# Routing two tiles at a time, and zeroing most expert slots only where they stay empty

## The diff under test

The route matmul, the transpose of the picks, the choice of an expert and the scans that give membership and rank now handle a pair of tiles (one of each batch) at once. The two tiles lie in different partition groups, 32 apart, and each adds the count that the other left. Placing follows in pairs too. At the start only one of the four zeroing transfers is done, the slots of experts 0 and 1. For experts 2 to 7 the indices of the rows from the expert's count to 256 are computed on DVE during expert 0, two columns of 128 for each expert, and GpSimd writes zeros there by twelve indirect transfers; the SP queue waits for all of them ahead of the load of expert 2's rows. One half of a weight split (unit 2 of expert 0) goes from POOL to DVE, and the order in which POOL takes scatters and splits changes.

```diff
@@ -37,6 +37,8 @@
 PEELED = 3
 LAST_AT = (E - 1) * CAP
 Q = 32
+ROWS = 3 * Q + E
+BOTH = Q + E
 LATE = 4
 SPLIT_FROM = 5
 UNITS_FROM = 6
...
@@ -133,6 +136,11 @@
         p_early = sb("p_early", [P, FIRST])
         p_slot = sb("p_slot", [P, 2])
         early_u = sb("early_u", [P, FIRST], U32)
+        row_in_half = sb("row_in_half", [P, 1])
+        expert_at = sb("expert_at", [P, E])
+        empty_f = sb("empty_f", [P, 2, E])
+        empty_far = sb("empty_far", [P, 2, E])
+        empty_u = sb("empty_u", [P, 2, E], U32)
 
 
         w_raw = sb("w_raw", [P, RING, UNIT])
...
@@ -386,14 +396,10 @@
             sp.wait_ge(zeros_ok, 1)
             sp.wait_ge(warm_ok, 1)
             clear_slots(0)
-            clear_slots(1)
             for t in range(RING, TILES):
                 sp.wait_ge(xT_ok, t - RING + 1)
                 sp.wait_ge(scaled_ok, scaled_by(t - RING))
                 load_tile(t)
-                if t == RING:
-                    clear_slots(2)
-                    clear_slots(3)
                 if 0 <= t - UNITS_FROM < RING:
                     load_unit(0, t - UNITS_FROM)
             sp.wait_ge(lo_ok[0], 2)
@@ -419,6 +425,7 @@
                 for i in range(RING):
                     if i == RING - 1:
                         sp.wait_ge(first.xt, 2 * e + 4)
+                        sp.wait_ge(emptied, 32 * (E - 2))
                         sp.dma_start(x_in[:, :, :], slot_rows[bass.ds(e + 2, 1)].squeeze(0)).then_inc(first.x_in, 16)
                     sp.wait_ge(lo_ok[i], 2 * e + 4)
                     src = (w1 if i < 2 else w2)[bass.ds(e + 2, 1)].squeeze(0)
...
@@ -504,9 +515,9 @@
 
             def scatter(t):
 
-                pool.wait_ge(slot_ok, min(t + 1, TILES - LATE) if t < TILES - LATE else TILES)
+                pool.wait_ge(slot_ok, t // B * B + B if t < TILES - LATE else TILES)
                 if t == 0:
-                    pool.wait_ge(slots_zero, 16 * (SLOTS * DM // (P * UNIT)))
+                    pool.wait_ge(slots_zero, 16)
                 if t == TILES - LATE:
                     for a in range(2):
                         pool.wait_ge(x_in_halves[a], 16)
@@ -531,21 +542,31 @@
 
             for t in range(TILES - 1):
                 scale_qk(t + 1, (t + 1) % RING, (t + 1) % 2)
-                half = t - SPLIT_FROM - 1
-                if t == 4:
-                    scatter(0)
                 if t >= 4:
+                    scatter(t - 4)
+                if t == TILES - 2:
                     scatter(t - 3)
-                if t == TILES - 2:
                     low_late(TILES - 4)
                     low_late(TILES - 3)
-                if half >= 0:
+                half = {6: 0, 8: 1, 9: 2, 10: 3}.get(t)
+                if half is not None:
                     split_lo_half(half // 2, half % 2)
             pool.wait_ge(slot_hot_ok, 1)
             low_late(TILES - 2)
             low_late(TILES - 1)
             for t in range(TILES - LATE, TILES):
                 scatter(t)
+
+            def clear_empty(e):
+
+                for a in range(2):
+                    nc.gpsimd.indirect_dma_start(
+                        x_slots, bass.IndirectOffsetOnAxis(ap=empty_u[:, a, e:e + 1], axis=0), zeros[:, 0:DM], None,
+                        bounds_check=SLOTS - 1, oob_is_err=False).then_inc(emptied, 16)
+
+            pool.wait_ge(empty_ok, 1)
+            for e in range(2, E):
+                clear_empty(e)
 
             pool.wait_ge(routed_ok, 1)
             n_over = pool.snap(pool.value_load(n_over_i[0:1, 0:1], min_val=0, max_val=OVER))
...
@@ -932,55 +957,50 @@
                 nc.vector.tensor_reduce(logit[:, t, :], ps_x[:, :, P:P + E + 1].rearrange("p d e -> p e d"), AX_X,
                                         ALU.add).then_inc(logit_ok, 1)
 
-            def choose(t):
-
-                q = t % 2
-                dve.wait_ge(logit_ok, t + 1)
-                nc.vector.max(top_v[:, q, :], logit[:, t, 0:E])
-                link(nc.vector.tensor_scalar(fresh[:, q, :], logit[:, t, E:E + 1], fresh_below[:, 0:1], None, ALU.is_lt))
-                if t == B - 1:
+            def choose(p):
+
+                t = B * p
+                dve.wait_ge(logit_ok, t + B)
+                for b in range(B):
+                    nc.vector.max(top_v[:, b, :], logit[:, t + b, 0:E])
+                link(nc.vector.tensor_scalar(fresh[:, :], logit[:, t:t + B, E], fresh_below[:, 0:1], None, ALU.is_lt))
+                if p == 0:
                     nc.vector.memset(fresh_below[0:1, :], FRESH_BELOW)
-                link(nc.vector.max_index(top_i[:, q, :], top_v[:, q, :], logit[:, t, 0:E]))
-                link(nc.vector.tensor_copy(top_f[:, q, :], top_i[:, q, 0:1]))
-                if t >= 2:
-                    dve.wait_ge(pickT_ok, t - 1)
-                nc.vector.tensor_scalar(pick[:, q, 0:E], iota8_ps, top_f[:, q, :], fresh[:, q, :],
-                                        ALU.is_equal, ALU.mult)
-                nc.vector.tensor_scalar(pick[:, q, Q:Q + E], ones8_ps, fresh[:, q, :], None,
-                                        ALU.is_gt).then_inc(pick_ok, 1)
-
-            def run_experts(t):
-
-                q = t % 2
-                dve.wait_ge(pickT_ok, t + 1)
-                if t >= 2:
-                    dve.wait_ge(route_ok, t - 1)
-                link(nc.vector.tensor_copy(hold[:, q, :], ps_pick[Q:Q + E, 0:P]))
-                link(nc.vector.tensor_tensor_scan(member[:, q, :], hold[:, q, :], ps_pick[0:E, 0:P],
-                                                  member_f[:, q, P - 1:P] if t >= B else 0.0, ALU.mult, ALU.add))
+                nc.vector.max_index(top_i[:, 0, :], top_v[:, 0, :], logit[:, t, 0:E])
+                link(nc.vector.max_index(top_i[:, 1, :], top_v[:, 1, :], logit[:, t + 1, 0:E]))
+                link(nc.vector.tensor_copy(top_f[:, :], top_i[:, :, 0]))
+                if p:
+                    dve.wait_ge(pickT_ok, p)
+                for b in range(B):
+                    nc.vector.tensor_scalar(pick[:, b, 0:E], iota8_ps, top_f[:, b:b + 1], fresh[:, b:b + 1],
+                                            ALU.is_equal, ALU.mult)
+                nc.vector.tensor_scalar(pick[:, B:2 * B, 0:E], fresh[:, :].unsqueeze(2).broadcast_to([P, B, E]), 0.0, None,
+                                        ALU.is_equal).then_inc(pick_ok, 1)
+
+            def run_experts(p):
+
+                q = p % 2
+                dve.wait_ge(pickT_ok, p + 1)
+                if p >= 2:
+                    dve.wait_ge(route_ok, p - 1)
+                link(nc.vector.tensor_copy(hold[:, :], ps_pick[2 * Q:ROWS, 0:P]))
+                link(nc.vector.tensor_tensor_scan(member[:, q, :], hold[:, :], ps_pick[0:BOTH, 0:P],
+                                                  member_f[:, 1 - q, P - 1:P] if p else 0.0, ALU.mult, ALU.add))
                 link(nc.vector.tensor_tensor_scan(rank[:, q, :], ones_ps, member_f[:, q, :],
-                                                  rank[:, 1 - q, P - 1:P] if t else 0.0, ALU.mult, ALU.add))
-                nc.vector.tensor_tensor(rank_own[:, q, :], rank[:, q, :], member_f[:, q, :], ALU.mult).then_inc(rank_ok, 1)
-
-            def place(t):
-
-                q = t % 2
-                dve.wait_ge(route_ok, t + 1)
-                link(nc.vector.tensor_scalar(far[:, q, :], ps_route[:, E + 1:E + 2], float(CAP), FAR, ALU.is_gt, ALU.mult))
-                nc.vector.tensor_copy(route_tok[:, t, :], ps_route[:, 0:E + 2])
-                link(nc.vector.tensor_scalar(slot_f[:, t:t + 1], ps_route[:, E:E + 1], far[:, q, :], None, ALU.add))
-                nc.vector.tensor_copy(slot_u[:, t:t + 1], slot_f[:, t:t + 1]).then_inc(slot_ok, 1)
-
-            def place_late():
-
-                at = TILES - LATE
-                for q, routed in enumerate((ps_route, ps_xT)):
-                    both = routed[:, 0:2 * (E + 2)].rearrange("p (t n) -> p t n", t=2)
-                    tiles = slice(at + q, TILES, 2)
-                    link(nc.vector.tensor_scalar(late_far[:, q, :], both[:, :, E + 1], float(CAP), FAR, ALU.is_gt, ALU.mult))
-                    nc.vector.tensor_copy(route_tok[:, tiles, :], both)
-                    link(nc.vector.tensor_tensor(slot_f[:, tiles], both[:, :, E], late_far[:, q, :], ALU.add))
-                    nc.vector.tensor_copy(slot_u[:, tiles], slot_f[:, tiles]).then_inc(slot_ok, 2)
+                                                  rank[:, 1 - q, P - 1:P] if p else 0.0, ALU.mult, ALU.add))
+                link(nc.vector.tensor_copy(other_count[Q:BOTH, q:q + 1], rank[0:E, q, P - 1:P]))
+                nc.vector.scalar_tensor_tensor(rank_own[:, q, :], rank[:, q, :], other_count[:, q:q + 1], member_f[:, q, :],
+                                               ALU.add, ALU.mult).then_inc(rank_ok, 1)
+                link(nc.vector.tensor_copy(other_count[0:E, 1 - q:2 - q], rank[Q:BOTH, q, P - 1:P]))
+
+            def place(p):
+
+                dve.wait_ge(route_ok, p + 1)
```

(157 more changed lines are left out.)

## The computation

```python
# 1. decayed linear attention, batch 2, 8 heads, 768 positions, head_dim 64, in blocks
out = intra(q, k, v, lam) + (q * lam_pow) @ kv_state     # kv_state is carried from block to block
# 2. mixture of experts on x (2, 768, 512), E=8, F=1024
for b in range(B):
    prev_e = -1
    for s in range(S):
        fresh_e = int(np.argmax(logits[b, s]))
        e = fresh_e if s == 0 or local_gate[b, s] < 0.5 or prev_e < 0 else prev_e
        prev_e = e                                       # the choice runs along the sequence
        p = softmax(logits[b, s])
        out[b, s] = p[e] * (relu(x[b, s] @ w1[e]) @ w2[e])
# 3. gated causal convolution with 5 taps, then a projection
out = sigmoid(conv(x, conv_w)) * (x @ w_val) @ w_out
```

## Where the time went without the edit

| | us |
|---|---|
| median of 3 runs | 346.91 (346.9 to 347.42) |
| span of the profiled execution | 345.0 |
| PE busy | 337.2 (98%) |
| DVE busy | 236.2 (68%) |
| ACT busy | 177.2 (51%) |
| POOL busy | 68.9 (20%) |
| share of the chain that ended last, PE / DVE | 85% / 8% |

### Its profile

How to read it: one execution, slowest core, us unless ns; L and a number is a source line. 1 busy time by engine, 2 the same in 40 slices (tenths; PEclk the granted TensorE clock), 3 DMA queues, 4 the chain that set the end, 5 groups by cost and what they waited for, 6 DMA issues and landing times.

```text
span 345.0 us, 6786 instructions
## 1 busy us (share of the span) xinstructions
PE 337.2 (98%) x2558; PEld 304.9 (88%) x2558; DVE 236.2 (68%) x513; ACT 177.2 (51%) x300; POOL 68.9 (20%) x66
## 2 busy tenths in 40 slices
PE   8999999979999999999999999999999999999996
PEld 7888888869989889899899898998999898889986
DVE  5779999986974826818629357277183799999910
ACT  2334555514734635628346357274473887577422
POOL 3634899944000000000000000000220650000000
DMA  7999999343894593693764936937321450100112
GB/s 192 417 410 405 403 404 399 139 170 124 279 339 175 161 345 121 262 330 124 252 234 125 349 138 235 345 113 259 108 63 48 139 155 30 61 32 30 65 61 91
DMA packets 31148, 70.15 MB, mean 203 GB/s; under 512 B 2704, under 2 KB 3216, under 8 KB 30608
## 3 DMA queue, kind: packets, MB, share of 16 engines
q1 hardware_dynamic: 26192, 59.25, 47.4%
q0 software_dynamic: 1920, 6.29, 5.5%
q10 hardware_dynamic: 3008, 4.22, 3.3%
HBM read 55.08 MB, written 14.68 MB: 202 GB/s over the span
## 4 chain that ended last, share of the span: by engine, by line
PE 85%; DVE 8%; ACT 2%; DMA 2%; issue 2%; POOL 0%; SPq 0%; DVEq 0%; ACTq 0%; POOLq 0%
PE bank L1274 81%; DMA qkv_sb<-qkv 2%; DVE w_raw L1205 2%; PE bank L1431 2%; ACT w_raw L771 1%; DVE scores_sb L914 1%; DVE w_sp L1169 1%; DVE bank L961 1%; DVE member_rank L959 1%; ACT w_raw L773 1%; PE bank L1344 1%; DVE w_raw L1220 0%; DVE hold L958 0%; PE bank L1477 0%; DVE x_all L1177 0%
## 5 line engine op out<-in xcount | busy, mean ns | idle before, releaser
L1274 PE MATMUL bank<-w_sp,h_sp 128*128 128x512 f32 (+1 forms) x480 | 106.8, 381 | 0.1
L1274 PEld LDWEIGHTS bank<-w_sp,h_sp 128*128 128x128 f32 x480 | 86.4, 188 | 16.8 <-DVE w_raw L1220 0.3
L1274 PE MATMUL bank<-x_sp,w_sp 128*128 128x256 f32 x768 | 93.6, 283 | 0.0
L1274 PEld LDWEIGHTS bank<-x_sp,w_sp 128*128 128x128 f32 x768 | 93.1, 192 | 0.5
L1004 DVE TENSOR_TENSOR w_sp<-w_raw,w_sp 128x1024 fp32r<-128x1024 f32 x63 | 74.4, 1221 | 11.8 <-ACT w_sp L631 11.5
L631 ACT ACTIVATE w_sp<-w_raw 128x1024 fp32r<-128x1024 f32 x68 | 68.5, 1056 | 13.6 <-PE bank L1274 13.6
L1084 DVE SCALAR_TENSOR_TENSOR h_sp<-bank,h_sp 128x512 fp32r<-128x512 f32 x32 | 22.0, 689 | 57.4 <-ACT h_sp L670 57.4
L670 ACT ACTIVATE h_sp<-bank 128x512 fp32r<-128x512 f32 x32 | 19.1, 598 | 46.5 <-PE bank L1274 46.5
L574 POOL DMA_INDIRECT x_all<-y_slots,early_u x3 | 3.8, 1277 | 165.2 <-DMA y_slots<-y_out 164.6
L1274 PE MATMUL bank<-w_sp 128*128 128x384 f32 x192 | 35.5, 338 | 0.5 <-ACT w_sp L757 0.5
L1274 PEld LDWEIGHTS bank<-w_sp 128*128 128x128 f32 x192 | 33.5, 188 | 2.0 <-DVE w_sp L1169 0.8
(11 more groups left out here) (147 smaller groups left out, 381.5 us busy)
## 6 DMA issues: line engine op xcount, KB each, us to landing
w_raw<-w SPq DMA_DIRECT2D x32, 1024.0 KB, 5.7
qkv_sb<-qkv SPq DMA_DIRECT2D x22, 512.0 KB, 12.4
x_slots<-zeros SPq DMA_DIRECT2D x4, 1024.0 KB, 15.0
x_in<-x_slots SPq DMA_DIRECT2D x7, 512.0 KB, 6.8
y_slots<-y_out ACTq DMA_DIRECT2D x7, 512.0 KB, 5.5
out<-x_in SPq DMA_DIRECT2D x11, 256.0 KB, 2.0
w_raw<-w_val SPq DMA_DIRECT2D x1, 1024.0 KB, 5.2
w_raw<-w_out SPq DMA_DIRECT2D x1, 1024.0 KB, 6.3
```

Source lines behind the costliest of these rows:

```text
L1274: return nc.tensor.matmul(o, lhsT, rhs, start=start, stop=stop, skip_group_check=free)
```

## On the chip

The edit cost 5.7% of the run time.

The changed kernel takes 367.0 us (366.7 to 367.17, 4 runs) against 346.9 us: ratio 1.0567, interval 1.055 to 1.0584. It is 20.1 us slower where about 4 us less were forecast.

The account below looks back on a forecast made before the run. The prediction took PE to bound the kernel up to 56 us, DVE from 56.58 to 75.24 us, then PE. Mainly from experts starting 3 to 5 us earlier, it forecast 346.9 minus 4.1, 342.8 us, range 340.6 to 344.8.

Parts of the forecast that it names:

- 1.6 us sooner: PE in the tiles before the tail: eight fewer transposes and route matmuls, about 0.2 us each, return about 1.6 us.
- DVE's work per pair: Tail from 56.58 us: expert and rank scans run once, so DVE would need about 14 us rather than 18.7.
- The experts begin 3 to 5 us earlier: End of the tail: x_in near 68 us, late rows near 73 us instead of 76, experts 3 to 5 us earlier.
- Overlaps PE work and gives little by itself: Zeroing at the start: the 3 MB taken away overlaps PE work and gives little by itself.
- 16 were forecast: Twelve indirect clears on idle POOL: some 1.3 us each with issue, from about 88 to 104 us.
- The feared stall of 6 us: Expert 2's rows and last weights: clears taking twice as long stall PE about 6 us, total 349 us; chance of slower 0.05.

## Looking back

### Why the prediction was wrong

**The main cause: one operation that had moved from PSUM to SBUF.** The prediction let PE run through the tiles without a wait and even 1.6 us sooner, for eight short matmuls fewer. It took DVE's work per pair from the lengths of the operations before and counted only how many fell away; a wait of PE for DVE in the tiles was put at nothing. That step failed: it did not look at where each new operation reads, and PE waited 2.5, 4.5 and 3.5 us for the flags of three pairs. The kernel before wrote the "not fresh" flags with a 128x8 operation that reads ones in PSUM (0.21 to 0.22 us each time); the change writes them with one of 128x16 that reads and writes SBUF alone. Free, that takes 0.17 us. While GpSimd works through its elementwise operations it is held, and it took 3.13, 5.12 and 4.12 us, each time to within 0.1 us of the end of GpSimd's row. PE waits for these flags, as the transpose of the picks stands in its path in every pair. With the flags read from PSUM again and nothing else changed, the kernel took 352.6 us instead of 367.0, and the late rows of the last two tiles began at 75.7 us instead of 89.9. With two plain 128x8 operations on ones in SBUF it took 368.5 us (one run), so neither the broadcast nor the width was at fault.

The place of the operand alone did not make the loss. Ones in SBUF in the kernel before cost 0.7% (349.7 us), with 1.92 us as the longest hold. In the changed kernel DVE writes slot_u just ahead of the flags and so releases a scatter, on which GpSimd had waited 3.3 us; its queued work then runs without a break while the flags are due. That this alignment makes the holds long is read from the traces; no run put GpSimd's order back or took its work away.

That GpSimd is what holds the flags rests on the ends: in the tiles of the changed kernel and behind them seven small SBUF operations (four of flags, three of two columns) were held by 0.4 us or more, and each ended 0.02 to 0.04 us after a GpSimd operation. By the Trainium skill's page "SBUF — State Buffer", section "SBUF: two separate sides", VectorE in a two-port mode and GpSimd share a port pair with an exclusive lock for the whole instruction. By the Trainium skill's page "VectorE: DVE Perf Modes", section "Why PSUM operands drop a tier", a PSUM operand excludes the two-port mode. The traces agree on who is held, but the wait was longer than one instruction: 5.12 us went over operations of 2.35, 1.26 and 1.04 us.

**The clock multiplied it.** PE's stops of 2.5, 4.5 and 3.5 us were followed by stretches at the lower of its two levels (1.2 instead of 2.4 GHz): the granted clock was 0.67 in the mean from 50 to 60 us, and 16 matmuls took 1.97 us instead of 1.09. With dummy matmuls in the stops the clock stayed at full from 50 to 60 us and the last late rows began 6.0 us earlier, though the flags were held as long. So of the 13.9 us by which the late rows began later, about 6 came from idling; the other 7.9 stayed with the stops filled and are the holds, less what the pairs gained.

**A second, unrelated stop.** After expert 7, at the branch over the part for experts that overflow, PE stood 3.6 us with nothing awaited, instead of 0.5, and the next 36 matmuls took 8.07 us instead of 6.51. Six more warm-up matmuls at the start of PE's program removed it and 4.1 us of the changed kernel's time. The prediction could not have had this from its rows. That the stop hangs on PE's program is shown, by five kernels with it and five without; why is not.

**The gain of the pairs was there, and partly misplaced.** "The experts begin 3 to 5 us earlier" needed x_in at about 68 us and the last pair's transpose behind it, late rows at 73 us. With the flags read from PSUM and the two-column operations split into single columns, only the one-hot operations were still held; x_in's matmuls began at 67.7 us and the last late rows at 74.3: the path was named rightly and was 1.3 us too short, as PE stood 2.9 us for x_in and the clock dropped again (0.83 from 60 to 80 us). Moving that transpose ahead of the early rows, with six warm-up matmuls, gave 72.5 us and 344.7 us in total, 0.9% faster than before. So with other operands and another order the pairs give 3.3 us of the 4.1 that were forecast.

**The zeroing.** "Overlaps PE work and gives little by itself" held as worded: alone on the kernel before, the new zeroing gave a ratio of 0.9973. In company with the pairs the statement misleads, both ways. In the changed kernel the new zeroing cost about 3 us (363.9 us with the old one), and in the traces most of it is a longer hold in pair 1 (3.13 us instead of 0.92): without the wait for the old zeroing, GpSimd's first scatter and the work behind it fell on those flags. In the kernel with the transpose moved ahead, the old zeroing cost 3.2 us at the last late rows, since the qkv loads then came too late (13.3 us to land instead of 8.7). The twelve indirect clears, begun at 103 us in the changed kernel and 0.97 to 1.97 us each, took 17.3 us where 16 were forecast. They ended soon enough, but with less to spare than forecast: expert 2's rows were loaded from 125.9 us for transposes at 129.5 us, which took 1.02 us instead of 0.87. The feared stall of 6 us behind them did not occur; the loss has another cause.

### What to carry to other kernels

Before pricing a DVE operation by its length elsewhere, look at where its operands lie and whether GpSimd is at work at that time. Here scalar and copy operations from SBUF to SBUF with 2, 8 or 16 elements in each partition waited for up to three GpSimd operations, while those that read their tensor from PSUM, or had a single column, did not. It must be the tensor: one-hot operations that read theirs from SBUF and only the scalar of each partition from PSUM were held too (2.21 us instead of 0.35). Look also at what a DVE result releases on GpSimd just before such an operation. An odd-looking constant in PSUM in a tuned kernel is worth asking about. After an edit that shortens an engine's program, compare its far stages too, and fill short waits of PE ahead of long matmul stages.

### What was not expected of the hardware

- A two-element copy took 2.15 us and a 16-element operation up to 5.12 us while GpSimd worked, against 0.17 us alone; one-element copies took 0.21 us for two in the same place.
- The hold could outlast the GpSimd operation during which it began (three operations on end), yet in the kernel before with ones in SBUF it always ended with the first one. In pairs 1 to 3 the flags were written during an indirect scatter that was followed at once by elementwise operations, and were held; in pair 4, during a scatter followed by another scatter, they took 0.17 us. With plain ones in SBUF, though, the two flag operations of pair 4 took 0.47 and 0.35 us and ended with the scatter. What the scatter itself holds was not settled.
- Six matmuls more at the head of PE's program removed a stop of 3.6 us some 280 us later, while six fewer in the kernel before made none.
